# A mixture-of-experts kernel: the first expert's second part turned round and cut to 128 rows, the second expert's weights asked for in blocks of columns

## The chip, the core and the metric

The kernel runs on one core of one Trainium2 chip. The metric is the device time of one execution in microseconds (us). The core has a matrix engine (TensorE, PE), a vector engine (VectorE, DVE), a scalar engine (ScalarE, ACT), GpSimd (POOL) and a queue engine (SyncE, SP). Transfers are issued by SP or by POOL and carried by the core's 16 DMA engines.

## The reference

Attention over a window and block summaries gives x (1536 rows of 512). A gate picks two of eight experts for each row, and each expert is a small network of its own; a last dense network follows. The part that matters here:

```python
top2 = np.argpartition(-noisy_logits, 2, axis=1)[:, :2]
...
for e in range(E):
    for k in range(2):
        mask = top2[:, k] == e
        h = np.maximum(x[mask] @ w1[e], 0.0)          # w1[e]: 512 x 1024
        out[mask] += top2_w[mask, k, None] * (h @ w2[e])  # w2[e]: 1024 x 512
```

How many rows an expert gets depends on the inputs. The reference's own routing on its inputs gives the eight experts 343, 393, 365, 410, 324, 427, 371 and 439 rows; of expert 0's 343 rows, 217 lie among the first 896 rows of x.

## The kernel before, in words

All large products are made in three passes (`three_passes`, L389 to L392): each operand is split into a high and a low part, and high x high, high x low and low x high are summed. A weight thus arrives twice by DMA, once raw (`w_raw`) and once rounded (`w_hi`), and a subtraction makes `w_lo`.

Rows of x are scattered by POOL into a sorted array in memory (`x_sorted`, one region of 1536 rows for each expert), as soon as their expert and place are known. Expert 0 is always worked on first; the other seven follow in descending order of their row counts, which DVE finds out at the end of routing (L1311 to L1335). Each place in this order has a fixed number of rows (`HEADS`: 448, 448, 432, ... 352). Rows beyond it go to overflow steps, which did not run in the profiled execution. Because an expert is worked on with a fixed number of rows, what lies behind its last real row is cleared: SP writes 448 rows of zeros behind each expert's rows (`clear_rows`, L333) and then loads the rows (`load_rows`, L429) into `xb`.

Expert 0 is done in two parts, so that it can start while routing still runs. The first part has 256 rows from the first seven of twelve row tiles (`up_early`, `down_early`, PE L1699 to L1705). The second part has the rest, `PART2` = 192 rows (`second_part`, PE L1784, ACT L790, DVE L1442). In it the **up** product holds 128 columns of `w_hi` or `w_lo` in the array while 192 rows of x stream past; the hidden layer so comes out with its columns on the partitions, as the **down** product wants it. Down holds 128 rows of the hidden layer and streams 512 columns of w2. The 64 odd rows are done with both halves held together (L1743 to L1747) and summed by `y_sum`. Between the last down products PE turns the second expert's rows (`turn_next`, `turn_rows` L1717), which ACT and DVE split into `x_hi` and `x_lo`.

POOL's program is one line of work. After its last scatter (L647) it waits for the tables (L650), reads which expert is second (L651), waits for the second part's rows (L652), issues 16 DMAs of 512 KB for that expert (`load_weights`, L562: eight pieces of 1024 columns or rows, raw and rounded), and only then subtracts, piece by piece (`split_piece`, L557). PE's `do_head(1)` waits until all four pieces of w1 are split (L1768), since a piece of w1 is 128 rows with all 1024 columns. The third expert's weights are asked for after the second's are split (L656 on).

SP too works strictly in order: the second part's rows (L486), the clear for the second expert (L488), its rows when the clear has landed and the second part's rows are turned (`load_head`, L438), the clear for the third, and so on.

Of the kernel before, what the change touches and what calls it, by code (L numbers as in the profile page):

```python
# [48 lines left out]
HEADS = (HEAD, HEAD, 432, 416, 400, 384, 368, SHORT)  # L49
LONG = sum(rows > 3 * P for rows in HEADS)  # L50
OVER = 8
PART = 2 * P
PART2 = P + HALF
# [56 lines left out]
def units_before(p):  # L110
    return KF * p + (KF if p else 0)


def turns_before(p):
    return sum(len(row_tiles(HEADS[i])) for i in range(p))


def bass_program(nc, qT, kT, v, w_gate, noise, w_pieces, w_in, w_out, s_b, consts, masks, out):
# [4 lines left out]
    with ExitStack() as ctx:  # L123
# [122 lines left out]
        x_lo = moe.tensor("x_lo", [P, KD, HEAD], F32R)  # L246
        h_hi = moe.tensor("h_hi", [P, 2, FT, HEAD + HALF], F32R)
        assert moe.at <= top.at + XB_BYTES + HOLE_BYTES + 3 * FG * CHUNK * 4
        moe = Place(top.at + XB_BYTES + HOLE_BYTES + 3 * FG * CHUNK * 4)
        ysb = moe.tensor("ysb", [P, 4, DM], F32)  # L250
        h_lo = moe.tensor("h_lo", [P, 2, FT, HEAD], F32R)
# [81 lines left out]
        def clear_rows(eng, row):  # L333
            half = HEAD // 4
            eng.dma_start(x_sorted[bass.ds(row, HEAD), :].rearrange("(p j) d -> p j d", j=4),
                          zrow[0:half, :].unsqueeze(1).broadcast_to([half, 4, DM])).then_inc(zeros_done, 16)
# [42 lines left out]
        def early_block(w, i):  # L379

            kind, g = EARLY_BLOCKS[i]
            if kind == "down":
                return piece(w, 0, KD + g)
            return w[:, 0:W2AT].rearrange("p (k n) -> p k n", k=KD)[:, :, g * FT * P:(g + 1) * FT * P]
# [11 lines left out]
        def _(sp):  # L396
# [46 lines left out]

            def store_head(p):
# [37 lines left out]
            sp.dma_start(y_sorted[PART:SHORT, :], zrow[0:SHORT - PART, :]).then_inc(y_cleared, 16)  # L482
            sp.wait_ge(scattered, 32 * NT)
            sp.wait_ge(half_ready, 2)
            second = sp.value_load(t_half[0:1, 0:1], min_val=0, max_val=PART)
            load_part((0, 1), second, PART2)  # L486
            sp.wait_ge(tables_ready, 1)
            clear_head(1)  # L488
            for p in range(E - 1):
                load_head(p + 1)  # L490
                if p + 2 < E:
                    clear_head(p + 2)
# [7 lines left out]
                if p == 1:  # L500
                    for at, to, per in ((2 * N - LEAST, YUSED - 768, 1), (YUSED - 768, YUSED, 8)):
# [6 lines left out]
            sp.wait_ge(tables_ready, 2)  # L508
# [35 lines left out]
        def _(pool):  # L544
# [107 lines left out]
            pool.wait_ge(head.xb_in[1], 16)  # L652
            load_weights(1, e, 1, w_source)
            pool.wait_ge(pieces_split, PIECES)
            split_weights(1, 1)
            with pool.Fori(1, LONG // 2 + 1) as i:  # L656
                for slot in range(2):
                    p = pool.snap(2 * i + slot)
                    e = pool.value_load(t_ord[0:1, bass.ds(p, 1)], min_val=0, max_val=E - 1)
                    pool.wait_ge(head.y_done, 4 * (p - 1))  # L660
# [303 lines left out]
        def _(dve):  # L964
# [452 lines left out]
            def do_head(p):  # L1417
                if p == 1:
                    gates_in()
# [695 lines left out]
```

## Time and profile before

| | us |
|---|---|
| median of 3 runs (678.66 to 687.28) | 679.35 |
| the profiled execution | 679.39 |
| its span on the core | 677.7 |
| PE busy in it | 664.2 |
| POOL busy in it | 307.8 |
| DVE busy in it | 269.4 |
| ACT busy in it | 210.1 |

The profiled execution agrees with the median within 0.04 us, and 1.69 us of it lie outside the span. PE is busy for nearly the whole span, in all of its parts; the granted TensorE clock is full except in one of forty slices. A high busy share says that PE is the bound, but not whether its work could be had in fewer or better filled products; for that the length of single products is to be read. The chain of waits names what PE waited for where it did wait.

### The profile page before, as it was taken

What the parts mean: (1) busy time and instruction counts of PE and PEld (TensorE: products, weight loads), DVE (VectorE), ACT (ScalarE), POOL (GpSimd) and SP (SyncE); (2) the same over time, 40 slices, a digit from 0 to 9 for tenths busy, and PEclk for the clock granted to TensorE, in tenths of its full rate; (3) what the DMA queues carried; (4) which work ended last, traced back from release to release, by engine and by line L of the source; (5) the groups of instructions that cost most, each with busy time, mean ns of one, the idle gap of its engine ahead of it and who ended that gap; (6) DMA issues with size and microseconds to landing.
All of it is one profiled execution on the core that took longest, in us unless ns stands there. A gap on an engine that the chain in (4) does not pass through costs nothing.

```text
span 677.7 us, 10466 instructions
## 1 busy us (share of the span) xinstructions
PE 664.2 (98%) x4028; PEld 556.7 (82%) x4033; DVE 269.4 (40%) x624; ACT 210.1 (31%) x493; POOL 307.8 (45%) x278
## 2 busy tenths in 40 slices
PE   8999999999999999999999999999999999999998
PEld 4575778978898998889898988888888888888886
DVE  6676776241422316212212175662424235052230
ACT  2766873221312212121122214232234213251131
POOL 1636525768998585979899426002040020200000
PEclk9999899999999999999999999999999999999999
DMA  9997334899989593958988899802030020100001
GB/s 251 301 276 264 126 110 160 293 397 343 392 310 335 199 404 113 390 195 277 370 297 289 288 378 298 304 1 62 1 125 0 1 62 1 63 0 1 1 0 62
DMA packets 53128, 131.13 MB, mean 193 GB/s; under 512 B 6950, under 2 KB 8230, under 8 KB 53078
## 3 DMA queue, kind: packets, MB, share of 16 engines
q0 software_dynamic: 28080, 82.62, 34.3%
q1 hardware_dynamic: 24998, 47.83, 21.6%
q8 instruction: 33, 0.54, 0.3%
q14 instruction: 17, 0.14, 0.1%
HBM read 104.23 MB, written 25.41 MB: 191 GB/s over the span
## 4 chain that ended last, share of the span: by engine, by line
PE 90%; DMA 4%; DVE 3%; POOL 1%; issue 1%; ACT 1%; POOLq 0%; ACTq 0%
PE ps L390 25%; PE ps L392 25%; PE ps L391 25%; DMA w_hi<-in_w_pieces_dram 3%; PE ps L1578 2%; PE ps L1606 2%; PE ps L1629 2%; PE ps L1654 2%; PE ps L1720 1%; PE ps L1592 1%; PE ps L1745 1%; PE ps L1746 1%; PE ps L1671 1%; PE ps L1573 1%; PE ps L1947 1%
## 5 line engine op out<-in xcount | busy, mean ns | idle before, releaser
L560 POOL TENSOR_TENSOR w_lo<-w_raw,w_hi 128x1024 fp32r<-128x1024 f32 x56 | 134.1, 2417 | 20.3 <-DMA w_hi<-in_w_pieces_dram 18.4
L390 PE MATMUL ps<-x_hi,w_hi 128*128 128x192 f32 (+7 forms) x256 | 85.8, 335 | 1.8 <-POOL w_lo L560 1.5
L753 ACT ACTIVATE h_hi<-ps 128x192 fp32r<-128x192 f32 (+7 forms) x64 | 30.9, 483 | 176.8 <-PE ps L392 176.8
L392 PE MATMUL ps<-x_hi,w_lo 128*128 128x192 f32 (+7 forms) x256 | 85.6, 334 | 0.0
L391 PE MATMUL ps<-x_lo,w_hi 128*128 128x192 f32 (+7 forms) x256 | 85.5, 334 | 0.0
L1500 DVE SCALAR_TENSOR_TENSOR sqr<-relu,sbb 128x512 f32<-128x512 f32 x48 | 36.2, 753 | 113.0 <-ACT relu L924 112.3
L391 PE MATMUL ps<-y_lo,w_hi 128*128 128x512 f32 (+1 forms) x200 | 76.1, 381 | 0.0
L390 PE MATMUL ps<-y_hi,w_hi 128*128 128x512 f32 (+1 forms) x200 | 76.1, 381 | 0.0
L392 PE MATMUL ps<-y_hi,w_lo 128*128 128x512 f32 (+1 forms) x200 | 76.1, 381 | 0.0
L390 PE MATMUL ps<-w_hi,g_hi 128*128 128x512 f32 x192 | 75.5, 393 | 0.0
L392 PE MATMUL ps<-w_hi,g_lo 128*128 128x512 f32 x192 | 74.8, 390 | 0.0
L391 PE MATMUL ps<-w_lo,g_hi 128*128 128x512 f32 x192 | 74.7, 389 | 0.0
L390 PE MATMUL ps<-w_hi,h_hi 128*128 128x512 f32 (+2 forms) x176 | 70.7, 402 | 0.0
L392 PE MATMUL ps<-w_hi,h_lo 128*128 128x512 f32 (+2 forms) x176 | 68.9, 392 | 0.0
L391 PE MATMUL ps<-w_lo,h_hi 128*128 128x512 f32 (+2 forms) x176 | 68.8, 391 | 0.0
L682 POOL DMA_INDIRECT yg<-y_sorted,ord_i x20 | 21.1, 1057 | 85.5 <-DVE ymix L1476 76.5
L924 ACT ACTIVATE relu<-ps 128x512 f32<-128x512 f32 x48 | 28.6, 595 | 94.3 <-PE ps L392 94.3
L1064 DVE SCALAR_TENSOR_TENSOR h_lo<-ps,h_hi 128x384 fp32r<-128x384 f32 (+3 forms) x64 | 32.6, 511 | 58.9 <-ACT h_hi L753 58.9
L390 PEld LDWEIGHTS ps<-x_hi,w_hi 128*128 128x128 f32 x256 | 48.2, 188 | 4.1 <-issue 1.9
L1062 DVE SCALAR_TENSOR_TENSOR h_hi<-ps,h_hi 128x64 fp32r<-128x64 f32 (+3 forms) x40 | 8.2, 204 | 104.3 <-ACT h_hi L753 104.3
L391 PEld LDWEIGHTS ps<-x_lo,w_hi 128*128 128x128 f32 x256 | 48.2, 188 | 1.6
L392 PEld LDWEIGHTS ps<-x_hi,w_lo 128*128 128x128 f32 x256 | 48.2, 188 | 0.7
(242 smaller groups left out, 1186.1 us busy)
## 6 DMA issues: line engine op xcount, KB each, us to landing
w_raw<-in_w_pieces_dram POOLq DMA_DIRECT2D x56, 512.0 KB, 13.5
w_hi<-in_w_pieces_dram POOLq DMA_DIRECT2D x56, 512.0 KB, 14.7
x_sorted<-zrow SPq DMA_DIRECT2D x7, 896.0 KB, 13.5
xb<-x_sorted SPq DMA_DIRECT2D x22, 256.0 KB, 6.9
y_sorted<-ysb SPq DMA_DIRECT2D x22, 256.0 KB, 2.1
w_raw<-in_w_pieces_dram SPq DMA_DIRECT2D x8, 512.0 KB, 6.5
w_hi<-in_w_in_dram POOLq DMA_DIRECT2D x8, 512.0 KB, 7.5
w_raw<-in_w_in_dram SPq DMA_DIRECT2D x8, 512.0 KB, 8.8
```

What stands on the lines that cost most here:

```text
L390: pe.matmul(acc, l_hi, r_hi, start=start, stop=False, skip_group_check=True)
L391: pe.matmul(acc, l_hi, r_lo, start=False, stop=False, skip_group_check=True)
L392: return pe.matmul(acc, l_lo, r_hi, start=False, stop=stop, skip_group_check=True)
L560: pool.tensor_tensor(piece(w_lo, slot, k), piece(w_raw, slot, k), piece(w_hi, slot, k).bitcast(F32), ALU.subtract).then_inc(pieces_split, 1)
L682: pool.indirect_dma_start(out=dst, out_offset=None, in_=y_sorted[0:YUSED, :], in_offset=bass.IndirectOffsetOnAxis(ord_i[:, t, O_Y + c:O_Y ...
L753: act.activation(hi[:, i // FT % 2, i % FT, 0:rows], ps[:, i % FT, 0:rows], ACT.Relu).then_inc(sg.hhi_ready, 1)
L924: act.activation(relu[:, i % 2, :], ps[:, 5 - i % 2, :], ACT.Relu).then_inc(relu_ready, 1)
L1064: dve.scalar_tensor_tensor(out=lo[:, at, i % FT, 0:rows], in0=ps[:, i % FT, 0:rows], scalar=0.0, in1=hi[:, at, i % FT, 0:rows].bitcast(F32 ...
L1500: dve.scalar_tensor_tensor(out=sqr[:, :], in0=relu[:, i % 2, :], scalar=sbb[:, 0:1], in1=relu[:, i % 2, :], op0=ALU.mult, op1=ALU.mult).th ...
L1578: mm = pe.matmul(banks[a][j * HALF:(j + 1) * HALF, p * P:p * P + COLS], q_sb[b][r, p, at:at + HALF], kwin[r, s % 2, p, j, :], start=False, ...
L1606: pe.matmul(ps[:, bank, :], zb[:, 0:P], zb[:, :], start=True, stop=True)
L1629: mm = pe.transpose(ps[0:COLS, 4 + a, p * P:(p + 1) * P], prob[:, s % 2, a * PAIRS + p, :], ident[:, :])
```

## The change

What it does, place by place.

- **The second part** has `PART2` = 128 rows instead of 192, so `HEADS[0]` is 384. Up now holds the 128 rows of x and streams 512 columns of w1 at a time (24 products of 512 columns). Its result has rows on the partitions, so ACT copies it out (`hrow`), PE turns it with eight transposes, ACT and DVE split it (`hs_hi`, `hs_lo`), and down follows with 24 products. The 64-row half tile and its `y_sum` are gone here.
- **The second expert's weights** come as eight blocks in the order in which PE uses them: 256 columns of all of w1 (runs of 1 KB in memory where a whole piece has runs of 4 KB), then 256 rows of w2, and so on. `do_head(1)` waits block by block. POOL still issues all 16 DMAs first, then splits the blocks in that order.
- **Rows ahead of the clear**: SP loads the second expert's first 128 rows before any clear (an expert that is second has at least 220 rows), then clears 256 rows in place of 448, waits for it, and loads the other three tiles.
- **Routing's tail** moves forward: the last ranks on PE before `down_early(0, 1)`, the last routing group and the expert order on DVE ahead of several splits; the tables are made in three pieces, and `t_yrow` and the gates' first half (`gates_in`) run inside the second part. The gates' second half (`gates_out`) goes from the second expert to the third.
- **Smaller moves on SP**: the clear of 96 rows of `y_sorted` waits for the second block's split, so the clear for the third expert and the stores of the first part come later.

```diff
-PART2 = P + HALF
+PART = 2 * P
+PART2 = P
+HEADS = (PART + PART2, HEAD, 432, 416, 400, 384, 368, SHORT)
+SURE = -(-(2 * N - N) // (E - 1))
+MAYBE_EMPTY = -(-(HEAD - SURE) // (2 * HALF)) * 2 * HALF
...
+            def load_second_head():
+                row = sp.value_load(t_row[0:1, 1:2], min_val=0, max_val=(E - 1) * CAP)
+                for t, m in enumerate(row_tiles(HEADS[1])):
+                    if t == 1:
+                        fill = sp.value_load(t_fill[0:1, 1:2], min_val=0, max_val=E * CAP)
+                        clear_rows(sp, fill, 2, MAYBE_EMPTY)
+                        sp.wait_ge(zeros_done, 32)
+                    if t == 3:
+                        sp.wait_ge(head.xb_turned, 3)
+                    at = row if t == 0 else sp.snap(row + t * P)
+                    sp.dma_start(xb[0:m, t, :], x_sorted[bass.ds(at, m), :]).then_inc(head.xb_in[t], 16)
...
-            load_part((0, 1), second, PART2)
-            sp.wait_ge(tables_ready, 1)
-            clear_head(1)
+            sp.wait_ge(tables_ready, 2)
+            sp.wait_ge(scattered, 32 * NT)
+            load_part((3,), second, PART2)
+            load_second_head()
+            sp.wait_ge(pieces_split, PIECES + 2)
+            sp.dma_start(y_sorted[PART:SHORT, :], zrow[0:SHORT - PART, :]).then_inc(y_cleared, 16)
...
-            pool.wait_ge(head.xb_in[1], 16)
-            load_weights(1, e, 1, w_source)
+            pool.wait_ge(head.xb_in[3], 32)
...
+            for i in range(PIECES):
+                load_block(i)
             pool.wait_ge(pieces_split, PIECES)
-            split_weights(1, 1)
+            for i in range(PIECES):
+                split_block(i)
...
+                x_split(head, 2, x_lo, x_hi, 0, PART2, 7)
+                y_tables()
+                gates_in()
+                for i in range(2):
+                    dve.wait_ge(head.hhi_ready, KF + 3 + i)
...
+                def w1_there(g):
+                    if p == 1:
+                        pe.wait_ge(pieces_split, PIECES + early_at("up", g))
...
             def second_part():
-                pe.wait_ge(head.xlo_ready, 4)
+                pe.wait_ge(head.xlo_ready, 3)
+                for i in range(2):
+                    for k in range(KD):
+                        cols = slice(k * F + i * DM, k * F + (i + 1) * DM)
+                        mm = three_passes(pe, ps[:, i, :], x_hi[:, k, 0:PART2], x_lo[:, k, 0:PART2], w_hi[:, cols], w_lo[:, cols],
+                                          k == 0, k == KD - 1)
+                    mm.then_inc(head.up_done, 1)
...
+                turn_hidden(0)
+                turn_hidden(1)
+                turn_next(0)
+                turn_next(1)
+                pe.wait_ge(head.hlo_ready, KF + 2)
+                down_hidden(0)
+                down_hidden(1)
+                turn_next(2)
+                pe.wait_ge(head.hlo_ready, KF + SECOND)
+                down_hidden(2)
+                turn_next(3)
+                down_hidden(3).then_inc(head.y_done, 1)
```

How this moves instructions stands below for three places. A row gives the line in that kernel's own numbering, the operation, what is written and read, its size, and what it waits for.

PE, from the turn of the second part's rows to its first up products: before, then now. `xb` is the rows as loaded, `x_hi` and `x_lo` the same turned and split.

```order
L1720 MATMUL ps<-ident,xb 128x128 [waits head_xb_in0,rank_read,head_y_read]
L1720 MATMUL ps<-ident,xb 128x64 [waits head_xb_in1]
...
L390 MATMUL ps<-x_hi,w_hi 128x192 [waits head_xlo_ready]
L391 MATMUL ps<-x_lo,w_hi 128x192
L392 MATMUL ps<-x_hi,w_lo 128x192
...
L390 MATMUL ps<-w_hi,h_hi 128x512 [waits head_hlo_ready]
```

```order
L1781 MATMUL ps<-ident,xb 128x128 [waits head_xb_in3,rank_read,head_y_read]
...
L407 MATMUL ps<-w_hi,x_hi 128x512 [waits head_xlo_ready]
L408 MATMUL ps<-w_lo,x_hi 128x512
L409 MATMUL ps<-w_hi,x_lo 128x512
...
L1864 MATMUL ps<-ident,hrow 128x128 [waits head_hhi_ready]
...
L1781 MATMUL ps<-ident,xb 128x128 [waits head_xb_in0]
L1781 MATMUL ps<-ident,xb 128x128 [waits head_xb_in1]
L407 MATMUL ps<-w_hi,hs_hi 128x512 [waits head_hlo_ready]
```

The up products stream 512 columns of weights where they streamed 192 rows, and the second expert's first two tiles are turned, and waited for, ahead of all down products.

SP, from the second part's rows to the second expert's: before, then now. `t_fill` and `t_row` are the tables that say where to clear and where to load.

```order
L467 DMA xb<-x_sorted 128x512
L467 DMA xb<-x_sorted 64x512
L427 TENSOR_LOAD t_fill [waits tables_ready]
L335 DMA x_sorted<-zrow 448x1x512
L439 TENSOR_LOAD t_row
L432 ISA [waits zeros_done,head_xb_turned]
L432 DMA xb<-x_sorted 128x512
```

```order
L497 ISA [waits scattered,tables_ready]
L497 DMA xb<-x_sorted 128x512
L463 TENSOR_LOAD t_row
L472 DMA xb<-x_sorted 128x512
L466 TENSOR_LOAD t_fill
L345 DMA x_sorted<-zrow 256x1x512
L472 ISA [waits zeros_done]
L472 ISA [waits head_xb_turned]
L472 DMA xb<-x_sorted 64x512
L519 DMA y_sorted<-zrow 96x512 [waits pieces_split]
```

One tile is loaded ahead of the clear, three behind it, and the clear is 256 rows long.

POOL, from the wait for the second part's rows to its first subtraction: before, then now.

```order
L549 ISA [waits head_xb_in1]
L549 DMA w_raw<-in_w_pieces_dram 128x1024
L555 DMA w_hi<-in_w_pieces_dram 128x1024
...
L549 DMA w_raw<-in_w_pieces_dram 128x2x512
...
L560 TENSOR_TENSOR w_lo<-w_raw,w_hi 128x1024 [waits hi_in0,raw_in0,pieces_split]
```

```order
L692 ISA [waits head_xb_in3]
L692 DMA w_raw<-in_w_pieces_dram 128x4x256
L692 DMA w_hi<-in_w_pieces_dram 128x4x256
...
L692 DMA w_raw<-in_w_pieces_dram 128x2x512
...
L697 TENSOR_TENSOR w_lo<-w_raw,w_hi 128x4x256 [waits hi_in0,raw_in0,pieces_split]
```

The four pieces of w1, of 128 runs each, have become four blocks of 512 runs each.

## Rows read from the trace of the kernel before

**Rows 1.** The page: busy time, share of the span, instructions.

```profile
PE 664.2 (98%) x4028; PEld 556.7 (82%) x4033; DVE 269.4 (40%) x624; ACT 210.1 (31%) x493; POOL 307.8 (45%) x278
```

**Rows 2.** Busy time by stretch: length, PE, PEld, DVE, ACT, POOL; clock, DMA share, GB/s.

```profile
97.00:122.00 25.00, 24.35 (x159) 21.49 (x160) 17.31 (x64) 10.58 (x19) 12.63 (x12) 1.00 0.33 127
122.00:143.80 21.80, 21.76 (x152) 19.48 (x151) 5.68 (x21) 5.80 (x14) 17.56 (x19) 1.00 1.05 368
143.80:145.20 1.40, 0.00 (x0) 0.01 (x1) 1.37 (x3) 0.00 (x0) 1.28 (x1) 1.00 1.07 401
145.20:185.00 39.80, 39.78 (x192) 34.45 (x193) 11.99 (x30) 8.48 (x16) 33.95 (x27) 1.00 1.06 378
```

**Rows 3.** The chain of waits, its longest single piece: start, length, what.

```profile
125.04 17.54 DMA w_hi<-in_w_pieces_dram
```

**Rows 4.** PE in order of time: start, length, line, product [idle before].

```profile
117.78 1.24 PE L1720 MATMUL ps<-ident,xb 128*128 128x128 f32 x8 [0.49 <-DMA xb<-x_sorted]
121.84 0.25 PE L390 MATMUL ps<-x_hi,w_hi 128*128 128x192 f32 x1
127.17 0.41 PE L390 MATMUL ps<-w_hi,h_hi 128*128 128x512 f32 x1
129.48 0.25 PE L390 MATMUL ps<-x_hi,w_hi 128*128 128x192 f32 x1
137.09 1.04 PE L1720 MATMUL ps<-ident,xb 128*128 128x128 f32 x8
137.89 0.47 PE L390 MATMUL ps<-w_hi,h_hi 128*128 128x512 f32 x1
143.37 0.39 PE L1746 MATMUL ps<-w_lo,h_hi 128*128 128x512 f32 x1
145.22 0.44 PE L390 MATMUL ps<-x_hi,w_hi 128*128 128x448 f32 x1 [1.46 <-POOL w_lo L560]
```

**Rows 5.** ACT in order of time: the last table load and a copy of 512 columns.

```profile
100.60 1.28 ACT L778 ACT_TABLE_LOAD   x1
142.89 0.60 ACT L784 ACTIVATE ysb<-ps 128x512 f32<-128x512 f32 x1 [2.03 <-PE ps L392]
```

**Rows 6.** DVE in order of time: the tables, and the third expert's odd rows.

```profile
115.38 0.16 DVE L1313 COPY tb<-ps 128x8 f32<-128x8 f32 x1
119.36 0.17 DVE L1335 TENSOR_SCALAR t_fill<-tb 128x8 int32<-128x8 f32 x1
182.57 2.24 DVE L1352 COPY pay<-from_gap 128x12 f32<-128x12 f32 x1
227.92 0.69 DVE L1412 COPY yraw<-ps 48x512 f32<-48x512 f32 x1 [3.55 <-PE ps L1746]
```

**Rows 7.** POOL in order of time: scatter, weight DMAs, subtractions, next expert's DMA.

```profile
111.59 0.97 POOL L593 DMA_INDIRECT x_sorted<-x_sb,pos_i  x1 [0.30 <-issue]
121.18 0.62 POOL L549 DMA_DIRECT2D w_raw<-in_w_pieces_dram  x1 [8.62 <-issue]
122.36 0.56 POOL L549 DMA_DIRECT2D w_raw<-in_w_pieces_dram  x1
127.06 0.74 POOL L549 DMA_DIRECT2D w_raw<-in_w_pieces_dram  x1
131.29 2.48 POOL L560 TENSOR_TENSOR w_lo<-w_raw,w_hi 128x1024 fp32r<-128x1024 f32 x1
159.99 0.58 POOL L549 DMA_DIRECT2D w_raw<-in_w_pieces_dram  x1
```

**Rows 8.** Line 485, where SP goes on after the last scatter has landed.

```profile
L485 SPq TENSOR_LOAD <-t_half x1: 472/472/472, 114.3 to 114.3; - x1
```

**Rows 9.** Line 467, the second part's rows, at 115 to 116 us.

```profile
DMA to landing us min/median/max: 2.4/2.5/2.7
```

**Rows 10.** Line 335, the clear for the second expert, at 120.3 us.

```profile
DMA to landing us min/median/max: 5.3/5.3/5.3
```

**Rows 11.** Line 432, the second expert's rows, four DMAs from 125.8 us.

```profile
DMA to landing us min/median/max: 6.9/8.9/10.2
```

More of the change, by code:

```diff
@@ L48 @@
 HEAD, SHORT = 448, 352
-HEADS = (HEAD, HEAD, 432, 416, 400, 384, 368, SHORT)
-LONG = sum(rows > 3 * P for rows in HEADS)
+PART = 2 * P
[3 more added lines that the diff above has]
+MAYBE_EMPTY = -(-(HEAD - SURE) // (2 * HALF)) * 2 * HALF
+LONG = 1 + sum(rows > 3 * P for rows in HEADS[1:])
 OVER = 8
-PART = 2 * P
-PART2 = P + HALF
+SECOND = 4
 PAIRED = [p for p in range(E) if 0 < HEADS[p] % P <= HALF]
@@ L331, in bass_program, with clear_rows @@
         block = ctx.enter_context(nc.Block())
[L333 to L336, printed above, removed]
+        def clear_rows(eng, row, per=4, rows=HEAD):
+            part = rows // per
+            eng.dma_start(x_sorted[bass.ds(row, rows), :].rearrange("(p j) d -> p j d", j=per),
+                          zrow[0:part, :].unsqueeze(1).broadcast_to([part, per, DM])).then_inc(zeros_done, 16)
         def overflow_steps(eng):
@@ L1333, in _, with expert_order @@
[L1333 to L1335 removed]
+            def expert_order():
+                dve.wait_ge(counts_done, 1)
+                dve.memset(key[:, 0:1], float(16 * N))
+                dve.tensor_copy(cnt, ps[:, 6, 0:E]).then_inc(head.y_read, 1)
+                dve.wait_ge(head.y_read, 1)
+                link(dve.scalar_tensor_tensor(out=key[:, 1:E], in0=cnt[:, 1:E], scalar=float(E), in1=iota[:, 1:E],
+                                              op0=ALU.mult, op1=ALU.subtract))
+                link(dve.tensor_tensor(gt, bc(key, E, 1), bc(key, E, 2), ALU.is_gt))
+                link(dve.tensor_reduce(after, gt, AX.X, ALU.add))
+                link(dve.tensor_tensor(hot_p, bc(after, E, 1), bc(iota, E, 2), ALU.is_equal))
+                link(dve.tensor_tensor(ho, hot_p, bc(iota, E, 1), ALU.mult))
+                link(dve.tensor_reduce(order, ho, AX.X, ALU.add))
+                dve.tensor_copy(t_ord[:, :], order).then_inc(tables_ready, 1)
@@ new lines, in row_tables @@
+            def row_tables():
+                dve.tensor_scalar(t_row[:, :], order, float(CAP), None, ALU.mult)
+                link(dve.scalar_tensor_tensor(out=shift, in0=cnt, scalar=float(-E * CAP), in1=ecap, op0=ALU.add, op1=ALU.add))
+                link(dve.scalar_tensor_tensor(out=room, in0=cnt, scalar=float(HEAD), in1=shift, op0=ALU.is_lt, op1=ALU.mult))
+                link(dve.tensor_tensor(hb, hot_p, bc(room, E, 1), ALU.mult))
+                link(dve.tensor_reduce(more, hb, AX.X, ALU.add))
+                dve.tensor_scalar(t_fill[:, :], more, float(E * CAP), None, ALU.add).then_inc(tables_ready, 1)
@@ new lines, in turn_next, with down_hidden @@
+                def turn_next(t):
+                    rows_there(head, turns_before(1), loads_of(1, t), t)
+                    turn_rows(t, row_tiles(HEAD)[t], head)
+                def down_hidden(g):
+                    for f in range(FT):
+                        at = W2AT + (g * FT + f) * DM
+                        mm = three_passes(pe, ps[:, 4, :], hs_hi[:, g, f, :], hs_lo[:, g, f, :], w_hi[:, at:at + DM], w_lo[:, at:at + DM],
+                                          g == 0 and f == 0, g == HGROUPS - 1 and f == FT - 1)
+                    return mm
```

172 lines of the change are left out of this document (88 added, 84 removed).

## The prediction, made before the changed kernel ran

> **What bounds the kernel now.** I read the page first: PE is busy for 664.2 of 677.7 us [rows 1], so a gain must come out of PE's own work, or out of the 13.5 us in which it waits. The windows by stretch then show where the change works: from 122 to 143.8 us (the first expert's second part) PE is full, from 143.8 to 145.2 it does nothing at all, and from 145.2 it is full again, all at clock 1.00 [rows 2]. The chain of waits says why: its longest single piece is 17.54 us of a weight DMA of the second expert [rows 3], and PE's row at 145.22 shows 1.46 us of idle time that POOL's subtraction ended [rows 4]. Two lines thus run side by side and end within 1.5 us of each other: PE's second part, and scatter, rows, weights, split. Shortening one alone would gain 1.5 us at most; the change shortens both.
>
> Last I read single products in order of time. 48 up products of 192 columns stand between 121.84 and 127.17, which is 0.111 us each; ten down products of 512 columns between 127.17 and 129.48, 0.231 us each [rows 4]. A column thus costs 0.58 ns in the short product and 0.45 in the long one. The up products are the badly filled ones.
>
> **PE's line, term by term.**
> - Up: 96 x 0.111 = 10.7 us become 24 x 0.231 = 5.5 us.
> - Down: 40 x 0.231 = 9.2 become 24 x 0.231 = 5.5, since the 64-row half tile is gone.
> - Turning the second expert's rows: 16 transposes, unchanged, about 1.7 us. Eight take 0.80 us (137.09 to 137.89) [rows 4].
> - Added: eight transposes of the hidden rows, 0.8 us by the same row. Between the up products and the second four of them stands ACT's copy of 512 columns, 0.60 us [rows 5], with the first four transposes as cover; I leave 0.6 us idle. The later copy and subtraction lie behind the first two tiles of the next expert's rows.
> - Before: 10.7 + 9.2 + 1.7 and some 0.3 of seams, 21.9 us. Now: 5.5 + 5.5 + 1.7 + 0.8 + 0.6, 14.1, say 14.2. **Gain 7.7.**
> - Turn of the second part's rows: four transposes in place of eight, gain 0.5; PE's 0.49 us of waiting for them [rows 4] goes too, because their load no longer stands behind a table read.
> - Early part: on ACT a table load of 1.28 us [rows 5] now comes ahead of the copy of the second early up product, and DVE does a routing step ahead of the first. Two down or up products then wait a little; I put **0.3 us** lost (bounds 0 and 1.3, the table load itself).
> - The 1.46 us at the end go, if the other line keeps up.
>
> Sum: 7.7 + 0.5 + 0.5 - 0.3 + 1.5 = 9.9 us, so the second expert would begin at 135.3 instead of 145.22.
>
> **Does the other line keep up?** Moving the expert order forward on DVE makes the tables ready earlier; before, `t_fill` ended at 119.53, 4.15 us after its first step at 115.38 [rows 6]. About 1 us of that leaves, and the last early splits go behind it; I put it at 113.9. But the last scatter is issued at 111.59 [rows 7] by a POOL that already has one waiting behind another, and has landed at 114.3, where SP goes on [rows 8]. So from now on the scatter decides, not the tables.
> - Second part's rows: 114.3 plus 2.5 us of landing [rows 9] is 116.8. PE was free for them at 117.3 (117.78 less 0.49 [rows 4]) and will be at 117.6. No wait.
> - POOL: before, its first weight DMA began at 121.18 [rows 7], 1.65 us after `t_fill`, a table read included. That read now lies ahead of the wait, so I take 0.7 us (ends 0.2 and 1.65): 117.5, **3.7 us earlier**.
> - POOL's sixteen issues: a DMA of 128 runs takes 0.56 us to issue, one of 256 runs 0.74 [rows 7]. The blocks of w1 have 512 runs, which no row shows. Ends: 0.74 (runs cost no more) and 2.2 (each run costs as in the 128-run row). I take 1.10, the straight line through the two rows, as it is their own slope. Eight of these and eight of 0.74 are 14.7 us, 132.2; the first subtraction takes 2.4 more, **134.6**. Ends: 131.7 and 143.4. PE comes at 135.3, so the slack is 0.7 us, and it is issue, not transfer, that sets it. The Trainium skill ("DMA: Bandwidth & Descriptors", section "Anatomy of one DMA — SWDGE (gpsimd) path") says that one can emit a lot of descriptors before the incremental cost shows up. By that rule the lower end would hold and the slack would be 3.6 us; the two rows above speak against it, for the cost shows between 128 and 256 runs, and I keep the slope.
> - Landing: before, POOL's first subtraction began 10.1 us after the first issue [rows 7], with both transfers there. The first block needs two transfers as well, and has until 132.2. Later blocks: a subtraction every 2.4 us against some 5 us of PE work between blocks.
> - Second expert's rows: after 114.3 come a tile, a table read, a tile, a table read: I put the clear at 116.7. A clear of 448 rows landed in 5.3 us [rows 10]; 256 rows, 4.5 (ends 2.5 and 5.3). Tile 1 is then issued at 121.2 beside the weights; there the four loads took 6.9 to 10.2 us, alone 2.5 [rows 9, 11]. With 6.9, the first in its row, it lands at 128.1; ends 121.7 and 132.2. PE wants it at 128.3, ahead of all down products: 121.0 plus 5.5 of up, 0.8 and 0.6 for the hidden rows, 0.4 for tile 0. At the late end it waits 3.9 us. Tiles 2 and 3 are wanted 3.3 and 5.2 us after tile 1.
>
> Both slacks are below 1 us, so I add 0.5 us of waiting: the second expert begins at 135.8, **gain 9.4 us**.
>
> **Behind it.** From 145.2 on PE is full [rows 2], and each later stage is moved forward as a whole. POOL's third-expert DMAs began at 159.99 [rows 7], 14.8 us after PE's start; now POOL is through at 132.2 + 8 x 2.45 = 151.8, 16.0 us after it. The margin shrinks by 1.2 us. The gates' second half moves on DVE to the third expert, where DVE stood idle for 3.55 us ahead of the odd rows; its longest step is 2.24 us [rows 6], the other three a few tenths, together 3.3. It fits. SP's later clear and stores have PE's 40 us ahead of them. I cost these at nothing.
>
> The profiled execution took 679.39, 1.69 more than its span; 679.39 - 9.4 = **670.0 us**. The median of the runs, 679.35, is the same within 0.1.
>
> **Rivals.**
> 1. *POOL's issue takes over.* At 2.2 us a block the first block is split at 143.4, and PE, done at 135.3, waits 8.1 us of the 9.9 away: 677.6. For it: POOL issues everything before it splits anything, and issue time does grow with runs. Against: doubling runs cost 0.18 us, not 0.56. Chance 0.13.
> 2. *Rows come late.* Tile 1 now has to pass through clear and weight traffic. At the slow ends PE waits 3.9 us: 673.4 (679.39 - 9.9 + 3.9). For it: the clear and the first weights start within a us of each other. Against: the clear is little over half as long, and there are no third-expert clear and no stores in flight. Chance 0.15.
> 3. *Slower: an overflow step.* Expert 0 has 343 rows, 217 in the first part, by the reference's own routing: 126 for 128 places. With three more rows in the second part, or with other inputs, one overflow step runs ahead of the last expert: 4.2 MB of raw weights at some 390 GB/s, 10.8 us; eight ACT copies of 1024 columns, at most 9.6 by the 0.60 for 512 [rows 5]; an expert of 352 rows, 352/448 of 39.8 [rows 2], 31. Together 51 us: 721. Before, 192 places held these rows. Against: two rows of margin, and ties are rare. Chance 0.03.
> 4. *Nothing changes*, because PE's saving turns into waiting for weights that come no earlier: they do come 3.7 us earlier by the scatter's row, and only 1 MB of them is needed. I count this in rival 1.
>
> More than 10.8 us can't come out of this place, since the removed PE work and waits sum to that without the 0.3 lost and with the idle 0.6 covered. For 2% (13.6 us) something else would have to get faster.
>
> **Chances and range.** Forecast, 668.5 to 672: 0.66. Rivals 2 and 1 lie at 672 to 678, 0.28; overflow 0.03; something unforeseen that helps, 0.03. A range of 668.0 to 677.0 leaves out the far end of rival 1, the overflow and what is unforeseen. Two per cent is about what a measurement of this kernel can tell from no change: faster by more 0.03, within 0.93, slower by more 0.04.
>
> **What would show it.** PE's second part about 14 us long with up products of 0.23 us; first weight DMA at 117 to 118; block issues near 1.1 us; PE's first 448-column product at 135 to 136.5. An idle row ahead of it that ends on POOL's subtraction speaks for rival 1, one ahead of the second turn of `xb` that ends on a DMA for rival 2. Wrong altogether would be: up products slower than 0.25 us, a lower clock in this stretch, or new idle time on PE behind 150 us.

## The result, and the profile after

| | before | after |
|---|---|---|
| median of 20 runs, us | 678.73 | 675.84 |
| ratio, 95% interval | | 0.9941 [0.9917, 0.9965] |
| span of the profiled execution | 677.7 | 674.5 |
| start of the first early product | 97.02 | 97.73 |
| from there to the second expert's first product | 48.20 | 39.17 |
| from there to the end | 580.68 | 576.77 |

By the ratio the change brought about 4 us (0.6%), and the two medians lie 2.9 us apart; 9.4 were forecast. The last two lines of the table are the ones to compare: what lies ahead of the first early product (256 columns, `xa_hi`) took 94.4 to 104.1 us in the executions of this study, with a mean granted clock there of 1.00 to 0.90, also where a kernel was untouched in that part. It is left out wherever single executions are compared below. So measured, **9.03 us were gained up to the second expert, and 5.12 lost again behind it**.

The gain first. SP, POOL and PE of the changed kernel in order of time (start, length, line, what [idle before]):

```profile
117.05 0.62 SPq L345 DMA_DIRECT2D x_sorted<-zrow  x1
122.05 1.94 SPq L472 DMA_DIRECT2D xb<-x_sorted  x3
```

```profile
118.07 0.84 POOL L692 DMA_DIRECT2D w_raw<-in_w_pieces_dram  x1 [5.26 <-DMA xb<-x_sorted]
129.06 0.86 POOL L692 DMA_DIRECT2D w_hi<-in_w_pieces_dram  x1
129.79 9.63 POOL L697 TENSOR_TENSOR w_lo<-w_raw,w_hi 128x1024 fp32r<-128x1024 f32 x4
```

```profile
121.61 0.39 PE L407 MATMUL ps<-w_hi,x_hi 128*128 128x512 f32 x1
127.90 0.66 PE L1864 MATMUL ps<-ident,hrow 128*128 128x128 f32 x4 [0.25 <-ACT hrow L845]
129.81 0.66 PE L1781 MATMUL ps<-ident,xb 128*128 128x128 f32 x4 [0.81 <-DMA xb<-x_sorted]
136.90 0.36 PE L407 MATMUL ps<-x_hi,w_hi 128*128 128x448 f32 x1
223.63 0.35 PE L409 MATMUL ps<-x_hi,w_lo 128*128 128x416 f32 x1
227.37 0.71 PE L407 MATMUL ps<-x_hi,w_hi 128*128 128x416 f32 x1 [3.39 <-DVE h_lo L1117]
```

The second part runs from 121.61 to 136.90, 15.29 us against 23.38 before (121.84 to 145.22 [rows 4]). POOL's first weight DMA comes at 118.07, and its last issue and first subtraction meet at 129.8. Nothing ahead of the 448-column product waits for POOL.

Then the last row: from 224.0 on (223.63 + 0.35), in a place where the kernel before had no idle time, PE stands still for 3.39 us. It waits for DVE's `h_lo`, the low part of the hidden layer. The stretches around it (length, PE, PEld, DVE, ACT, POOL; clock, DMA share, GB/s):

```profile
136.90:223.80 86.90, 86.90 (x425) 76.21 (x423) 26.53 (x49) 18.72 (x34) 71.33 (x57) 1.00 0.92 331
223.80:227.40 3.60, 0.21 (x2) 0.03 (x1) 3.30 (x14) 0.52 (x1) 3.60 (x7) 0.96 1.04 333
227.40:230.60 3.20, 3.20 (x9) 3.07 (x10) 0.48 (x2) 0.00 (x0) 3.20 (x6) 0.51 1.06 398
230.60:250.00 19.40, 19.40 (x96) 17.62 (x96) 2.62 (x8) 2.08 (x4) 17.65 (x10) 1.00 1.10 394
```

Behind the stall the granted clock is 0.51, the lower of the two levels, for 3.2 us. The nine products from 227.37 to 230.60 take 3.23 us where nine at 0.187 take 1.68 (24 products of this kind stand between 219.33 and 223.82): 1.55 us more. With the stall that is 4.94 of the 5.12 lost.

Why `h_lo` is late, on DVE of the changed kernel:

```profile
213.71 0.29 DVE L1105 TENSOR_TENSOR x_lo<-ps,x_hi 128x128 fp32r<-128x128 f32 x1 [0.74 <-ACT x_hi L796]
213.92 8.74 DVE L1411 TENSOR_SCALAR gap<-gate 128x12 f32<-128x12 f32 x1
222.70 0.23 DVE L1412 RECIPROCAL from_gap<-gap 128x12 f32<-128x12 f32 x1
222.96 0.18 DVE L1413 COPY pay<-from_gap 128x12 f32<-128x12 f32 x1
225.15 0.17 DVE L1463 TENSOR_TENSOR place_i<-used 128x8 int32<-128x8 f32 x1
227.34 0.54 DVE L1117 SCALAR_TENSOR_TENSOR h_lo<-ps,h_hi 128x384 fp32r<-128x384 f32 x1
```

and on POOL at the same time:

```profile
203.62 19.00 POOL L593 TENSOR_TENSOR w_lo<-w_raw,w_hi 128x1024 fp32r<-128x1024 f32 x8
```

The first step of `gates_out` (the gates' second half, four short steps), 12 elements a partition, shows 8.74 us. It ends 0.04 us after POOL's string of subtractions, eight in a row without a pause (203.62 + 19.00 = 222.62). Its input had been there since 168.6. The copy that took 2.24 us before [rows 6] takes 0.18 here, behind the string. So the 2.24 was a wait as well, which the kernel before shows once one looks beside it, on POOL and DVE:

```profile
179.86 2.38 POOL L560 TENSOR_TENSOR w_lo<-w_raw,w_hi 128x1024 fp32r<-128x1024 f32 x1
182.38 2.39 POOL L560 TENSOR_TENSOR w_lo<-w_raw,w_hi 128x1024 fp32r<-128x1024 f32 x1
```

```profile
181.65 0.62 DVE L1350 TENSOR_SCALAR gap<-gate 128x12 f32<-128x12 f32 x1
```

The step at 181.65 ends with one subtraction (182.24), the copy at 182.57 with the next (184.77).

### The profile page after: what moved, and what is told of

Its sections match the earlier page's. It is cut to its first block, busy times and chain, and to the rows that moved or that the text cites. A ratio compares the mean times of both kernels' runs of the same rounds, so it can differ in the third digit from the quotient of the medians.

```text
span 674.5 us, 10280 instructions
## 1 busy us (share of the span) xinstructions
PE 657.4 (97%) x3949; PEld 549.1 (81%) x3949; DVE 272.1 (40%) x607; ACT 209.6 (31%) x488; POOL 308.6 (46%) x278
## 4 chain that ended last, share of the span: by engine, by line
PE 90%; DVE 4%; DMA 3%; issue 1%; ACT 1%; POOL 0%; SPq 0%; ACTq 0%
PE ps L407 25%; PE ps L408 25%; PE ps L409 25%; PE ps L1639 2%; DMA xb<-x_sorted 2%; PE ps L1781 2%; PE ps L1667 2%; PE ps L1715 2%; PE ps L1690 2%; DVE gap L1411 1%; PE ps L1653 1%; PE ps L1634 1%; PE ps L1732 1%; PE ps L1806 1%; PE ps L1807 1%
## 5 line engine op out<-in xcount | busy, mean ns | idle before, releaser
L407 PE MATMUL ps<-x_hi,w_hi 128*128 128x448 f32 (+6 forms) x224 | 77.8, 348 | 3.7 <-DVE h_lo L1117 3.7
L802 ACT ACTIVATE h_hi<-ps 128x448 fp32r<-128x448 f32 (+6 forms) x56 | 28.3, 505 | 167.0 <-PE ps L409 167.0
L408 PE MATMUL ps<-x_lo,w_hi 128*128 128x448 f32 (+6 forms) x224 | 77.4, 346 | 0.0
L409 PE MATMUL ps<-x_hi,w_lo 128*128 128x448 f32 (+6 forms) x224 | 77.3, 345 | 0.0
L407 PE MATMUL ps<-w_hi,h_hi 128*128 128x512 f32 x168 | 67.5, 402 | 0.0
L409 PE MATMUL ps<-w_hi,h_lo 128*128 128x512 f32 x168 | 65.8, 392 | 0.0
L408 PE MATMUL ps<-w_lo,h_hi 128*128 128x512 f32 x168 | 65.7, 391 | 0.0
L1117 DVE SCALAR_TENSOR_TENSOR h_lo<-ps,h_hi 128x384 fp32r<-128x384 f32 (+2 forms) x56 | 30.4, 544 | 60.0 <-ACT h_hi L802 60.0
L981 ACT ACTIVATE g_hi<-sqr,sbb 128x512 fp32r<-128x512 f32 x48 | 34.8, 725 | 43.8 <-DVE sqr L1561 43.8
L1570 DVE SCALAR_TENSOR_TENSOR g_lo<-sqr,sbb,g_hi 128x512 fp32r<-128x512 f32 x48 | 36.0, 750 | 28.6 <-ACT g_hi L981 28.6
```

Of the source, the lines that this page charges most:

```text
L407: pe.matmul(acc, l_hi, r_hi, start=start, stop=False, skip_group_check=True)
L408: pe.matmul(acc, l_hi, r_lo, start=False, stop=False, skip_group_check=True)
L409: return pe.matmul(acc, l_lo, r_hi, start=False, stop=stop, skip_group_check=True)
L802: act.activation(hi[:, i // FT % 2, i % FT, 0:rows], ps[:, i % FT, 0:rows], ACT.Relu).then_inc(sg.hhi_ready, 1)
L981: act.activation(g_hi[:, g % 2, f, :], sqr[:, :], ACT.Identity, bias=sbb[:, 1:2]).then_inc(ghi_ready, 1)
L1117: dve.scalar_tensor_tensor(out=lo[:, at, i % FT, 0:rows], in0=ps[:, i % FT, 0:rows], scalar=0.0, in1=hi[:, at, i % FT, 0:rows].bitcast(F32 ...
```

## Experiments

Theory A: a DVE step with its operands in SBUF waits while POOL subtracts, and the whole string if the subtractions stand without a gap. The Trainium skill ("SBUF — State Buffer", section "Who interferes with whom") says that copies and `tensor_scalar` in their two-port modes and steps with two SBUF inputs contend with GpSimd for a shared port pair, that whichever starts first holds it for the whole instruction, and that `tensor_reduce` does not contend. The runs below agree on the forms (0.22 us for the reduction at 221.96 in e4, beside a subtraction) and differ on the length. Theory B: the gates' steps, or their place, are to blame.

All numbers in one table: "to 2nd" and "to end" run from the first early product of the profiled execution to the second expert's first product and to the end, us. Each ratio is taken against executions of the kernel before made beside that run, whose medians lie between 677.44 and 678.76. Where one row's "to end" is compared with another's, that is one execution against one.

| kernel | to 2nd | to end | median (runs) | ratio to before, 95% |
|---|---|---|---|---|
| before | 48.20 | 580.68 | 678.73 (20) | |
| after | 39.17 | 576.77 | 675.84 (20) | 0.9941 [0.9917, 0.9965] |
| e1 | 38.47 | 575.92 | 673.04 (7) | 0.9909 [0.9875, 0.9942] |
| e2 | 39.26 | 572.56 | 669.41 (6) | 0.9875 [0.9831, 0.9920] |
| e3 | 48.02 | 580.55 | 677.71 (14) | 0.9985 [0.9957, 1.0013] |
| e4 | 39.32 | 573.42 | 675.19 (1) | |
| e5 | 38.61 | 574.81 | 672.30 (7) | 0.9881 [0.9839, 0.9922] |
| e6 | 40.25 | 572.72 | 670.05 (4) | 0.9851 [0.9801, 0.9900] |
| e7 | 38.15 | 571.68 | 670.26 (4) | 0.9861 [0.9809, 0.9913] |
| e8 | 39.37 | 572.01 | 670.01 (1) | |
| e9 | 39.95 | 572.35 | 668.81 (1) | |
| e10 | 38.14 | 570.06 | 667.16 (5) | 0.9843 [0.9820, 0.9867] |

**e1, the gates back in the second expert**

```diff
-                if p == 2:
-                    gates_out()
+                if p == 1:
+                    gates_out()
+                if p == 2:
                     order_tokens()
```

> The changed kernel with one thing undone: VectorE makes the gates' second half in the second expert again (as before the change), and only order_tokens stays in the third. Theory A (VectorE and GpSimd cannot both work on SBUF operands: a VectorE step that reads and writes SBUF waits as long as GpSimd subtracts without a gap): the string of eight subtractions is still there, so the first step of order_tokens, the copy into ord_i, takes the gates' place and shows about 8.5 us where it showed 0.18; it ends with the string, at about 222.5 us, and TensorE still stands still for about 2.6 us (3.39 less the 0.7 of gate steps that no longer follow). Time about 675.0 us against 675.8 of the change. In the second expert the gates' steps cost nothing. Theory B (the gates' steps themselves are to blame, by their place or their wait for ScalarE's exponential): the stall goes, no step of order_tokens is longer than 0.25 us, and the time is 675.8 less 3.4 of stall and 1.4 of products at the lower clock behind it, 671.0 us.

DVE, POOL and PE:

```profile
171.06 0.18 DVE L1413 COPY pay<-from_gap 128x12 f32<-128x12 f32 x1
211.01 9.14 DVE L1451 COPY ord_i<-pay 128x32 int32<-128x32 int32 x1
```

```profile
201.13 18.97 POOL L593 TENSOR_TENSOR w_lo<-w_raw,w_hi 128x1024 fp32r<-128x1024 f32 x8
```

```profile
224.09 0.45 PE L407 MATMUL ps<-x_hi,w_hi 128*128 128x416 f32 x1 [3.03 <-DVE h_lo L1117]
```

The copy of `order_tokens`, which the change left in its place in DVE's program, is blocked in the gates' stead until the string's end (220.10), and PE still waits 3.03 us. Theory A holds; the move of the gates is worth only some 0.4 us of the stall. The median lies between both forecasts, but it holds the part ahead of the first early product; without it 0.85 us were gained on the changed kernel. Of these, 0.70 lie ahead of the second expert and are not the edit's: PE did not wait for the second tile there, for which it waited 0.81 us in the changed kernel.

**e2, both moved to where POOL only issues DMAs**

```diff
                 for i in range(KF):
                     up_split(head, units_before(p) + i, HEADS[p], i)
+                    if p == 3 and i == 0:
+                        gates_out()
+                    if p == 3 and i == 1:
+                        order_tokens()
...
-                if p == 2:
-                    gates_out()
-                    order_tokens()
```

> The changed kernel with the gates' second half and order_tokens moved on to the fourth expert, behind VectorE's first and second hidden split: there GpSimd issues sixteen weight DMAs for some 10 us and subtracts nothing. Theory A (steps blocked by GpSimd's subtractions): all thirteen steps take 0.15 to 0.25 us, TensorE shows no idle time over 0.1 us between 150 and 350 us and no product at the lower clock there: 675.8 - 3.4 - 1.4 = 671.0 us; the second expert's first product stays at 136 to 137.5 us. Theory B (some 2.9 us of small steps do not fit into VectorE's program in any place, since it has 1.6 us between two hidden splits): the hidden split behind them is late by 0.5 to 1.5 us, TensorE waits about as much, and the time is 672.5 to 674.

The stall and the lower clock are gone, and 4.2 us come back (576.77 to 572.56). Of the steps (they are fourteen) thirteen took 0.15 to 0.23 us, and the first 0.88, as it met the string's last 0.8 us. One forecast failed, on PE and DVE:

```profile
261.62 0.45 PE L407 MATMUL ps<-x_hi,w_hi 128*128 128x400 f32 x1 [1.22 <-DVE h_lo L1117]
```

```profile
250.41 1.26 DVE L1420 TENSOR_SCALAR tb<-tb 128x8 f32<-128x8 f32 x2
```

PE waits 1.22 us ahead of the fifth expert's third hidden unit, 0.31 in the changed kernel. The first two steps of the overflow tables took 1.26 us, since a subtraction ran until 251.43.

**e3, the kernel before with the gates moved, and nothing else**

```diff
...
-                if p == 1:
+                if p == 2:
                     gates_out()
-                if p == 2:
                     order_tokens()
```

> The kernel before with one part of the change alone: the gates' second half moved from the second to the third expert on VectorE, ahead of order_tokens. Theory A (blocked by subtractions): in the kernel before GpSimd subtracts nothing from 221.4 to 228.6 us, and VectorE comes to this place at 222.3, so the four steps take 0.8 us in all, in the 3.55 us of idle time that stood there: no stall, the time of the kernel before within 0.3 us, and the two steps that showed 0.62 and 2.24 us show 0.25 or less. Theory B (the place or the steps are to blame): a step of several us, TensorE idle for about 3 us ahead of the fourth expert's third hidden unit, and about 682 to 684 us.

DVE:

```profile
229.17 0.16 DVE L1350 TENSOR_SCALAR gap<-gate 128x12 f32<-128x12 f32 x1
229.62 0.18 DVE L1352 COPY pay<-from_gap 128x12 f32<-128x12 f32 x1
```

The two steps that showed 0.62 and 2.24 us take 0.16 and 0.18, no new idle row appears, and the time is the same. In that place, in the kernel before, the move is free: POOL's string had ended when DVE got there. What makes it dear in the changed kernel is what POOL does when DVE gets there.

**e4, gaps between POOL's subtractions**

```diff
                 for k in range(PIECES):
+                    if k > 0:
+                        pool.wait_ge(pieces_split, PIECES * p + k)
                     split_piece(p, slot, k)
```

> The changed kernel, with GpSimd waiting ahead of each subtraction until its own one before is done, so that there is a short gap between any two. Theory A with a hand-over only in gaps (in the changed kernel the eight subtractions overlap by some 0.15 us, start every 2.36 us and last 2.53; in the kernel before they stood 0.1 us apart): the gates' first step now ends at the first gap, after 2.5 us at most where it showed 8.74; the next steps that take SBUF operands wait for a gap each, so the whole row of thirteen may still end between 220 and 224 us and the time gains little, 673 to 676. Theory A without hand-over (whoever runs keeps the port until its queue is empty): the first step still ends with the string of eight. Theory B (not GpSimd at all): the first step still shows 8.7 us.

POOL's subtractions and DVE's steps:

```profile
214.43 2.39 POOL L593 TENSOR_TENSOR w_lo<-w_raw,w_hi 128x1024 fp32r<-128x1024 f32 x1
216.90 2.39 POOL L593 TENSOR_TENSOR w_lo<-w_raw,w_hi 128x1024 fp32r<-128x1024 f32 x1
219.37 2.39 POOL L593 TENSOR_TENSOR w_lo<-w_raw,w_hi 128x1024 fp32r<-128x1024 f32 x1
```

```profile
216.23 0.62 DVE L1413 TENSOR_SCALAR gap<-gate 128x12 f32<-128x12 f32 x1
216.88 0.23 DVE L1414 RECIPROCAL from_gap<-gap 128x12 f32<-128x12 f32 x1
217.15 2.18 DVE L1415 COPY pay<-from_gap 128x12 f32<-128x12 f32 x1
219.44 2.36 DVE L1453 COPY ord_i<-pay 128x32 int32<-128x32 int32 x1
221.96 0.22 DVE L1458 TENSOR_REDUCE used<-tbh 128x8 f32<-128x64 f32 x1
222.21 2.10 DVE L1459 TENSOR_TENSOR tbh<-chosen,tb 128x64 f32<-128x64 bf16 x1
```

With 0.08 us between two subtractions (216.82 to 216.90) each blocked step ends at the next gap, not at the string's end; the reciprocal runs beside a subtraction. Of the eight steps that fell into the string, four waited for a gap and the others did not. The stall fell to 1.33 us and, at full clock behind it, 3.4 us came back, more than expected.

**e8 and e9, one step more in the disputed place** (in e2, behind the fourth expert's turned rows)

```diff
+                if p == 2:
+                    dve.wait_ge(ge_ready, 1)
+                    link(dve.tensor_copy(from_gap[:, :], gap[:, :]))    # e9: dve.reciprocal
```

> The version with gates and order_tokens in the gap (e2), plus one copy of 128x12 from SBUF to SBUF on VectorE in the place where the change put the gates, in the middle of GpSimd's string of eight subtractions. Theory A (the copy is blocked until the string ends): it shows 8 to 9 us, ends within 0.3 us of the string, and TensorE waits 0.5 to 1.5 us ahead of the fourth expert's third hidden unit (the 3.03 us of e1 less the 2.1 us of steps that followed there). Theory B (no block): it shows 0.2 us, and nothing moves.

> The version with gates and order_tokens in the gap (e2), plus one reciprocal of 128x12 from SBUF to SBUF on VectorE, on the same operands and in the same place as the copy of e8. Theory A (not every step is blocked, only those forms that use the access which GpSimd holds; in the kernel before the reciprocal took 0.23 us while a subtraction ran): it shows 0.23 us and TensorE does not wait ahead of the fourth expert's third hidden unit. Theory B (every VectorE step on SBUF operands is blocked in this place): it shows 8 to 9 us, as the copy does.

DVE and POOL, of e8 and then of e9:

```profile
212.72 7.90 DVE L1489 COPY from_gap<-gap 128x12 f32<-128x12 f32 x1
201.59 18.99 POOL L593 TENSOR_TENSOR w_lo<-w_raw,w_hi 128x1024 fp32r<-128x1024 f32 x8
```

```profile
211.72 0.22 DVE L1489 RECIPROCAL from_gap<-gap 128x12 f32<-128x12 f32 x1
199.32 18.97 POOL L593 TENSOR_TENSOR w_lo<-w_raw,w_hi 128x1024 fp32r<-128x1024 f32 x8
```

Same operands, same place, both amid a string of eight: 7.90 us (to the string's end at 220.58) against 0.22. The form of the step decides. But the copy alone cost PE nothing, where I had expected 0.5 to 1.5 us of waiting: DVE's next `h_lo` was done at 222.62, and PE began the unit that needs it at 222.68. What cost 3.39 us in the changed kernel was the wait and the steps queued behind it.

**e6, whole pieces in place of column blocks** (in e2)

```diff
-                    dst = early_block(w, i, 1)
+                    dst, src = piece(w, 1, i), w_source(e, i)
...
-                        pe.wait_ge(pieces_split, PIECES + early_at("up", g))
+                        pe.wait_ge(pieces_split, PIECES + KD)
```

> The version with gates and order_tokens in the gap (e2), with the column blocks undone: the second expert's weights come in the old whole row pieces, so its first product needs four split pieces and not one block. Theory A (the blocks are what lets the other line keep up): issues still take about 11.7 us, the fourth subtraction ends 9.6 us after the first begins, at some 41.8 us after the first early product, where TensorE is ready at 39.3: TensorE waits about 2.5 us on GpSimd's subtraction, and the time is 2.5 us above that of e2, up to 4 if the clock falls behind the wait. Theory B (the earlier start of the first weight DMA alone is enough): the wait is under 0.5 us and the time that of e2.

POOL and PE:

```profile
116.99 0.62 POOL L692 DMA_DIRECT2D w_raw<-in_w_pieces_dram  x1 [5.41 <-DMA xb<-x_sorted]
117.60 0.57 POOL L692 DMA_DIRECT2D w_hi<-in_w_pieces_dram  x1
122.15 0.73 POOL L692 DMA_DIRECT2D w_hi<-in_w_pieces_dram  x1
```

```profile
136.73 0.44 PE L407 MATMUL ps<-x_hi,w_hi 128*128 128x448 f32 x1 [1.93 <-POOL w_lo L697]
```

PE waits 1.93 us for the fourth subtraction, as theory A says (2.5 expected), and the second expert begins 1.0 us later than in e2. To the end, where 2.5 us were expected, nothing is lost against e2 (572.72 and 572.56): the tables no longer meet a subtraction, and the 1.22 us of e2 are 0.32. This comparison hangs on tenths of a microsecond, though. In e8 and e9, which keep the blocks, that wait is 0.32 and 0.31 too, and against e8 (572.01) the whole pieces cost 0.7 us. So the blocks bring 0.3 to 1.0 us up to the second expert (against e9 and e2); what of it reaches the end, these single executions do not settle.

**e7, clear first** (in e2)

```diff
+                fill = sp.value_load(t_fill[0:1, 1:2], min_val=0, max_val=E * CAP)
+                clear_rows(sp, fill, 2, MAYBE_EMPTY)
+                sp.wait_ge(zeros_done, 32)
                 for t, m in enumerate(row_tiles(HEADS[1])):
-                    if t == 1:
...
```

> The version with gates and order_tokens in the gap (e2), with one part undone: SyncE clears first and loads all tiles of the second expert's rows behind it, where the change loads the first tile ahead of the clear. Theory A (the tiles behind the clear decide, since TensorE wants the first two within 1.5 us of each other): the clear is issued 1.1 us earlier, the second tile lands about 1.1 us earlier, the 0.90 us of TensorE's wait for it become 0.3 or less, the first tile is there in time or costs less than 0.3 us, and the time is the same or up to 0.9 us shorter. Theory B (the first tile behind the clear is late): TensorE waits 1 to 3 us ahead of the first tile's turn, and the time is 0.5 to 2 us longer.

SP:

```profile
114.69 0.62 SPq L345 DMA_DIRECT2D x_sorted<-zrow  x1
118.06 2.19 SPq L471 DMA_DIRECT2D xb<-x_sorted  x4
```

From the clear to the loads 3.4 us pass, against 5.0 in the changed kernel (117.05 to 122.05). PE waits for no rows, and the second expert begins 1.1 us earlier than in e2; 0.9 of it reach the end (571.68 for 572.56), and PE's wait ahead of the fifth expert's third hidden unit is 1.40 us. With the first tile ahead of the clear, PE's wait for the second tile is uneven: 0.81 us in the changed kernel, 0 in e1 and e6, 0.90 in e2, 0.96 in e4, 1.02 in e8, 1.62 in e9. With the clear first it is 0 in both executions (e7, e10). Loading rows ahead of the clear thus cost time here in most executions, not in all.

**e5, the tables in pieces, and e10, the best version**. In e5 (from e2) all forty-odd steps of the overflow tables go behind hidden splits, and PE does `down_hidden(0)` ahead of `turn_next(1)`; in e10 (from e7) only the steps behind the first 32 move. The comments below say which run a line belongs to.

```diff
                     up_split(head, units_before(p) + i, HEADS[p], i)
+                    if p == 3 and i in (2, 3):      # e5
+                        overflow_tables(7)
+                    if p == 4 and i < 4:            # e5
+                        overflow_tables(8)
...
+                    if p == 4 and i == 0:           # e10: the rest
+                        overflow_tables(100)
```

> The version with gates and order_tokens in the gap (e2), and two more moves: the forty steps of the overflow tables stand behind the hidden splits of the fourth and fifth expert while GpSimd issues DMAs, seven or eight at a time, where they stood in one row behind the fourth expert's turned rows (there their first step took 1.26 us, beside a subtraction, and TensorE waited 1.22 us); and TensorE does the first down block of the second part ahead of the turn of the second tile of rows, for which it waited 0.90 us. Theory A (each is what its wait's row says): both idle rows go to 0.3 us or less, and from the first early product to the end it takes 572.6 - 1.2 - 0.7 = 570.7 us; time about 667.5. Theory B (the tables' steps, 1.5 us and more in a place with 1.6 us of room, delay the hidden splits as much as before): the 1.22 us come back as several waits of a few tenths, and only 0.7 us are gained, 571.9 us and about 668.7.

> The version with gates and order_tokens in the gap and the clear first (e7), with the last ten or so of the forty steps of the overflow tables moved behind the fifth expert's first hidden split, where GpSimd issues DMAs; the first 32 stay behind the fourth expert's turned rows. Theory A (the tables were late by the 1.0 us that their first step waits for GpSimd's last subtraction, and 2 us of steps less behind it make that good): the 1.40 us ahead of the fifth expert's third hidden unit become 0.3 or less, from the first early product to the end it takes 571.7 - 1.1 = 570.6 us, and the time is about 668.5. Theory B (as in e5, the steps that are moved run into the next string of subtractions): a step of several us, TensorE waits 1 us or more there, and the time is 670 or more.

DVE, POOL and PE of e5, and a stretch of e10 (length, PE, PEld, DVE, ACT, POOL; clock, DMA share, GB/s):

```profile
269.20 8.51 DVE L1467 SCALAR_TENSOR_TENSOR tb<-cst,tb 128x8 f32<-128x8 f32 x1
```

```profile
269.85 0.77 POOL L588 DMA_DIRECT2D w_hi<-in_w_pieces_dram  x1
270.58 7.10 POOL L593 TENSOR_TENSOR w_lo<-w_raw,w_hi 128x1024 fp32r<-128x1024 f32 x3
```

```profile
278.44 0.70 PE L407 MATMUL ps<-x_hi,w_hi 128*128 128x400 f32 x1 [2.81 <-DVE h_lo L1117]
```

```profile
150.00:350.00 200.00, 200.00 (x1012) 178.65 (x1011) 53.77 (x151) 41.18 (x77) 173.81 (x150) 1.00 0.90 320
```

Both theories of e5 were too mild: its last pieces ran into the next string, one step of 8 elements took 8.51 us, and PE waited 2.81. That step began 1.38 us ahead of the string, while POOL's record still shows DMA issues, and ended with the string (277.7); another one, 3.46 us at 231.60, began 0.88 us ahead of a subtraction and ended with it. Why the wait begins so early, no run shows. The swap on PE did work (0.90 us of waiting became 0.19). In e10 two first steps still met the end of a string (1.36 and 1.34 us), but PE did not wait for them: it is busy for all of 150 to 350 us. To the end it takes 570.06 us, where 570.6 were expected, 10.6 less than the kernel before, and the ratio's interval lies clear of that of the change.

## Why the prediction was wrong

**The step that failed** stands under "Behind it": "each later stage is moved forward as a whole", and of the gates "its longest step is 2.24 us [rows 6], the other three a few tenths, together 3.3. It fits." I took a duration from a row that was a wait. The copy takes 0.18 us when POOL does not subtract; a step of a blocked form that meets POOL's string lasts until the string's end (8.74 us here, 9.14 in e1, 7.90 in e8). So what I had costed at nothing came to 4.94 us: the stall of 3.39 and the 1.55 lost at the lower clock.

And the stages did not move as a whole. Before, POOL's string and then DVE's first step in this place:

```profile
219.00 2.39 POOL L560 TENSOR_TENSOR w_lo<-w_raw,w_hi 128x1024 fp32r<-128x1024 f32 x1 [1.52 <-DMA w_hi<-in_w_pieces_dram]
```

```profile
222.30 0.17 DVE L1390 COPY ord_i<-pay 128x32 int32<-128x32 int32 x1
```

DVE came to this place 8.4 us earlier (213.92 for 222.30), but POOL, which had ended its string 0.9 us ahead of DVE before (221.4), now ended at 222.6. Its third expert's subtractions started earlier (163.83 for 169.90) but waited 10.6 us for weights, and ended at 193.75, not 189.8. In the trace these weights are now issued from 153.9, in the middle of SP's four row loads and three clears (151.5 to 156.2), where they came 6 us behind them before; that this is the reason was not tried. So even without the gates' move about half of the gain was lost again (e1: 9.73 us gained up to the second expert, 4.76 to the end), while the move alone was harmless (e3).

What I had named as "wrong altogether", new idle time on PE behind 150 us, is what happened; no rival gave it a mechanism. That 675.84 lies inside the range of 668.0 to 677.0 is luck: the range was that wide for rivals 1 and 2, and the time was lost elsewhere.

The other steps, against the trace after (all of its times are 0.71 us later by the start of the first early product, 97.73 for 97.02):
- PE's second part: 15.3 us with its waits; I had 14.2 and 0.5 of waiting. Up products 0.227 us each (24 from 121.61 to 127.05; 0.231 forecast). Idle 0.25 for ACT's copy (0.6), 0.81 for the second tile (0.5).
- Early part: 0.94 us gained where 0.7 was forecast (0.5 and 0.5 less 0.3). In all 9.03 of 9.4 up to the second expert: right.
- First weight DMA: 3.8 us earlier relative to the first early product (3.7 forecast).
- POOL's issues: sixteen in 11.7 us (118.07 to 129.79), 0.73 each; I had 14.7 us with 1.10 for a block. From start to start a block of 512 runs takes 0.74 to 0.85, one of 256 runs 0.70 to 0.73; e6 shows 0.56 on average for 128 runs in the same place. (The 0.56 and 0.74 that I had put a line through are lengths of rows that overlap a little.) The step from 128 to 256 runs does not go on at that slope, and the lower end was nearer. So was the Trainium skill's rule that many descriptors can be emitted before the cost shows ("DMA: Bandwidth & Descriptors", section "Anatomy of one DMA — SWDGE (gpsimd) path"), which I had weighed and set aside. The slack was 4.7 us (split by 132.2, wanted at 136.9), so rival 1 never came near.
- SP: clear at 117.05 (116.7), 4.8 us of landing (4.5), loads at 122.05 (121.2), PE let go at 129.8 (128.1). Rival 2 came true to 0.81 us of its 3.9.
- POOL's DMAs for the third expert: from 153.90, 17.0 us after PE's first product of the second (16.0).
- Rivals 3 and 4 did not occur.

Without this collision most of the forecast holds: e2, the same change with these steps elsewhere, gained 8.1 of the 9.4 us from the first early product to the end, and still had 1.22 us of waiting behind a smaller one.

## What to carry to other kernels

A short step with a long duration in a trace may be a wait, as the copy of 12 elements and 2.24 us was. Before its duration goes into a sum, look at what the other engines did until it ended. When an early stage gets shorter, list each engine's strings of work behind it, and ask which pairs that used to pass each other will now meet; engines do not move forward by the same amount. In this kernel DVE's small steps on SBUF operands belong where POOL issues DMAs, not where it subtracts (e2), with room left ahead of POOL's next string: in e5 a step that began 1.4 us ahead of it was caught.

## What the runs showed of the hardware

- The blocked forms, by rows: copy (7.90 and 9.14 us), `tensor_scalar` (8.74), `scalar_tensor_tensor` on two SBUF inputs (8.51), `tensor_tensor` on two (2.10). Not blocked beside a subtraction: reciprocal (0.22 and 0.23), `tensor_reduce` (0.22), and the splits that read PSUM (0.29 to 0.69 amid the string).
- The block lasted as long as POOL left no gap, not one instruction: eight subtractions that start every 2.36 us held it to the end (after, e1, e8), while 0.08 us between two let a blocked step through (e4). In e5 two steps were held from 0.88 and 1.38 us ahead of the first subtraction.
- After 3.39, 3.03 and 2.81 us of idle PE (after, e1, e5) the granted clock went to its lower level for about 3 us; after 1.93, 1.46, 1.33 and 1.22 us (e6, before, e4, e2) the products stayed at full speed. In e1 it fell 1.5 us after PE had started again: products every 0.187 us from 224.39, every 0.345 from 225.57 to 228.7.
